# Reordering the start and end of attention, the branch to the general path, and weight splitting at four places of a fused attention and mixture kernel

**Profile.** The page is one execution under the profiler, slowest core; times in us unless marked ns, Lnnn a source line. Parts: engine busy times, 40 slices in busy tenths (PEclk is TensorE's granted clock), DMA queues, the critical chain, the costliest instruction groups (busy, mean ns, idle before and its releaser), DMA issues.

```text
span 1389.8 us, 19871 instructions
## 1 busy us (share of the span) xinstructions
PE 1353.6 (97%) x7329; PEld 1227.1 (88%) x7329; DVE 801.1 (58%) x1455; ACT 619.4 (45%) x1317; POOL 326.9 (24%) x378
## 2 busy tenths in 40 slices
PE   6998999999999999999999999999999999999998
PEld 4777999999987989899898989899898989989897
DVE  7666667657667646464554647564554646455462
ACT  5785344425352526253442626353352625344350
POOL 4452404031403031230403020330303032130300
PEclk9999999999999999999999999999999999999999
DMA  6302212121212122121212131421212122221211
GB/s 235 108 20 63 92 31 84 54 77 46 77 47 76 46 82 77 57 79 55 92 46 77 46 91 47 129 84 46 91 46 76 48 89 76 61 92 31 76 32 61
DMA packets 44066, 98.73 MB, mean 71 GB/s; under 512 B 5312, under 2 KB 8384, under 8 KB 43968
## 3 DMA queue, kind: packets, MB, share of 16 engines
q1 hardware_dynamic: 43968, 97.42, 22.7%
HBM read 94.26 MB, written 3.15 MB: 70 GB/s over the span
## 4 chain that ended last, share of the span: by engine, by line
PE 83%; DVE 9%; ACT 3%; issue 2%; POOL 2%; DMA 1%; DVEq 0%; SPq 0%; ACTq 0%
PE bank L675 37%; PE bank L740 35%; PE bank L737 6%; DVE up_l L1270 2%; PE bank L553 1%; POOL up_raw L464 1%; DVE hid_l L1317 1%; PE bank L566 1%; DVE hid_h L1315 1%; ACT parts L985 1%; DVE parts L1286 1%; PE bank L586 1%; DMA up_raw<-w_up 1%; ACT prob L842 1%; PE bank L597 1%
## 5 line engine op out<-in xcount | busy, mean ns | idle before, releaser
L675 PE MATMUL bank<-xc_h,up_h 128*128 128x384 f32 x1120 | 377.2, 337 | 6.5 <-ACT bank L974 2.9
L675 PE MATMUL bank<-xc_h,up_l 128*128 128x384 f32 x1120 | 375.7, 335 | 0.0
L675 PE MATMUL bank<-xc_l,up_h 128*128 128x384 f32 x1120 | 375.6, 335 | 0.0
L740 PE MATMUL bank<-down_h,hid_h 128*128 128x512 f32 x768 | 300.1, 391 | 1.9 <-DVE down_l L1275 1.9
L740 PE MATMUL bank<-down_h,hid_l 128*128 128x512 f32 x768 | 300.4, 391 | 0.0
L740 PE MATMUL bank<-down_l,hid_h 128*128 128x512 f32 x768 | 300.2, 391 | 0.0
L464 POOL TENSOR_TENSOR up_raw<-up_raw 128x256 f32<-128x256 f32 x80 | 79.8, 998 | 908.2 <-DMA up_raw<-w_up 908.2
L1270 DVE TENSOR_TENSOR up_l<-up_raw,up_h 128x512 fp32r<-128x512 f32 (+1 forms) x237 | 202.1, 886 | 59.1 <-ACT up_h L912 58.1
L675 PEld LDWEIGHTS bank<-xc_h,up_h 128*128 128x128 f32 x1120 | 210.8, 188 | 14.1 <-issue 5.6
L675 PEld LDWEIGHTS bank<-xc_l,up_h 128*128 128x128 f32 x1120 | 210.7, 188 | 2.8
L675 PEld LDWEIGHTS bank<-xc_h,up_l 128*128 128x128 f32 x1120 | 210.8, 188 | 0.0
(11 more groups left out here) (118 smaller groups left out, 1485.4 us busy)
## 6 DMA issues: line engine op xcount, KB each, us to landing
up_raw<-w_up SPq DMA_DIRECT2D x80, 512.0 KB, 3.7
down_raw<-w_down SPq DMA_DIRECT2D x160, 256.0 KB, 2.7
k_sb<-kT SPq DMA_DIRECT2D x12, 288.0 KB, 4.8
q_sb<-qT SPq DMA_DIRECT2D x12, 256.0 KB, 4.0
v_sb<-v SPq DMA_DIRECT2D x12, 256.0 KB, 4.9
out<-x_sb SPq DMA_DIRECT2D x12, 256.0 KB, 2.6
vg_sb<-vg SPq DMA_DIRECT2D x2, 256.0 KB, 5.5
nraw<-sizes SPq DMA_DIRECT2D x1, 2.0 KB, 3.0
```

What stands on the lines that cost most here:

```text
L675: mm = nc.tensor.matmul(ps[:, 0:HALF], a[quad % UP_BUFS][:, w, k, :], b[x][:, k, :], start=(n == 0 and not add), stop=(n == 5), skip_group ...
L740: mm = nc.tensor.matmul(ps[:], x[a][:, t // 3, t % 3 * P:t % 3 * P + P], w[b], start=start, stop=stop)
```

**Timings so far.**

- median of three runs: 1390.67 us (1390.19 to 1392.24)
- profiled execution: 1391.4 us, its span 1389.8 us
- mean granted clock of PE: 0.996
- busy: PE, PEld: 1353.6 us (97%), 1227.1 us (88%)
- busy: DVE, ACT, POOL: 801.1, 619.4, 326.9 us

**Reference program.**

```python
scores = scale * np.matmul(q, k.transpose(0, 1, 3, 2))      # B=2, H=8, S=768, D=64
keep = is_global | is_local                                # first 8 keys, or the last 96
scores = np.where(keep, scores + bias, -1000000000.0)       # bias = -slope[h] * distance
a = np.exp(scores - scores.max(-1)); a = a / (a.sum(-1) + 1e-09)
x = (a @ v) as [1536, 512]
h = x @ w_in;  x = (h / (1 + exp(-h))) @ w_out             # 512 -> 2048 -> 512
P = exp(x @ w_gate - max), then 8 rounds of row and column scaling
out = sum over e of P[:, e] * (max(x @ w1[e], 0) @ w2[e])   # 8 experts, 512 -> 1024 -> 512
```

**Change tried.** It has six parts.

1. *Start.* POOL makes the flag `general` from `nval` in three steps, where DVE made it in four behind `distances(1)`. PE reads it behind the first four scores and branches there, with `If(wide > 0)` first, so that the whole of the tiled attention stands behind the general path's code; the other engines read it after group 11. `bias0` shrinks to its 128 used columns; of row 1's bias ACT makes heads 2 to 5 in place of 4 to 7.
2. *Rows 0 and 1.* DVE inverts 8 numbers there too; ACT widens row 0 behind the exponentials of group 3, POOL widens row 1.
3. *Casts in attention.* Six casts on ACT (quads 0 and 1) between groups 5 and 10 in place of three; POOL makes the low parts of both.
4. *End of attention.* PE turns the last row's reciprocals before its last `weigh`. DVE inverts and normalises earlier, and splits x slot 5 ahead of its last probability copies. ACT applies `Silu` to one column, splits slots 5 and 6 and then copies.
5. *First block and changes of x.* s = 0 splits quad 2 and one down tile in its first quad, and one or two down tiles in others. Where x changes, the down tiles are split ahead of next+1 and next+2, and SP loads the tile first.
6. *Gate.* Splits of next+1 and next+2 are spread among the rounds, on ACT both middle down tiles go ahead of next+2.

```diff
+        MID_BY_ACT = range(2, 6)
+        NVAL_STEPS = 5
...
                     if s == 0:
-                        next_up(quad + 2)
-                    next_down(tile + 2)
-                    next_down(tile + 3)
+                        for i in (2, 3, 4):
+                            next_up(i)
+                    for j in (2, 3, 4):
+                        next_down(tile + j)
                     if s == 0:
-                        next_up(quad + 3)
-                    next_down(tile + 4)
+                        next_up(quad + 5)
                     next_down(tile + 5)
-                    if s == 0:
-                        next_up(quad + 4)
-                    next_up(quad + 5)
+                    if s > 0:
+                        next_up(quad + 5)
                     for j in range(3):
+                        if s + 1 in turns:
+                            next_down(tile + 6 + j)
                         next_up(quad + 6 + j)
-                        next_down(tile + 6 + j)
+                        if s + 1 not in turns:
+                            next_down(tile + 6 + j)
...
+                pool.wait_ge(step, NVAL_STEPS)
+                then(nc.gpsimd.tensor_scalar(beyond[:, 0:1], nval[:, 1:2], 1.0, None, ALU.is_lt), beyond_ready)
+                then(nc.gpsimd.tensor_scalar(beyond[:, 1:2], nval[:, 0:1], float(G), beyond[:, 0:1], ALU.is_gt, ALU.add), beyond_ready)
+                nc.gpsimd.tensor_scalar(general[:], nval[:, 1:2], float(P + 1), beyond[:, 1:2], ALU.is_gt, ALU.add).then_inc(general_ready, 1)
...
+                widen(1)
+                sum_up(0)
+                sum_up(1)
+                pack(2)
+                widen(2)
+                low_up(0)
+                pack(3)
+                widen(3)
+                pack(4)
+                widen(4)
+                low_up(1)
+                pack(5)
+                widen(5)
                 pool.wait_ge(general_ready, 1)
                 wide = pool.value_load(general[0:1, 0:1], min_val=0, max_val=2)
-                pack(2)
...
-                attend(range(0, 4), QB)
+                attend(range(0, 1), QB)
                 pe.wait_ge(general_ready, 1)
                 wide = pe.value_load(general[0:1, 0:1], min_val=0, max_val=2)
-                attend(range(4, FIRST), QB)
-                with pe.If(wide < 1):
-                    attend(range(FIRST, LAST + 2), ROWS, {LAST: first_p1}, {LAST + 1: lambda: p5(0, 0)})
-                    first_p6()
                 with pe.If(wide > 0):
-                    attend(range(FIRST, FIRST + 2), QB)
+                    attend(range(1, FIRST + 2), QB)
                     attend_general()
                     open_bank(b_ps[0])
                     p1(0, 0)
                     p5(0, 0)
+                    first_p6()
+                with pe.If(wide < 1):
+                    attend(range(1, LAST), ROWS)
+                    first_p1()
+                    for pair in pairs(LAST - 1, ROWS):
+                        turn(pair)
+                    for pair in pairs(LAST - 2, ROWS):
+                        weigh(pair)
+                    turn_global(ROWS - 1)
+                    p5(0, 0)
+                    spread_rinv(ROWS - 1, ROWS)
+                    for pair in pairs(LAST - 1, ROWS):
+                        weigh(pair)
+                    weigh_global(ROWS - 1)
+                    pe.wait_ge(spread_kept, ROWS)
                     first_p6()
...
+                    elif first:
+                        split_up(2, 0)
+                        split_up(2, 1)
+                    elif s == 0:
+                        split_down(i)
                     elif i < 2:
                         split_down(s * FT + 2 * i)
                     keep_u2(s, i)
                     hidden11(s, i)
                     if i == 2:
                         split_up(quad + 1, 1)
-                    elif s == 0 and i < 2:
-                        split_up(quad + 1, 2)
-                        split_down(2 * i)
-                        split_down(2 * i + 1)
+                    elif first:
+                        split_up(2, 2)
+                        split_down(0)
+                    elif s == 0 and i == 1:
+                        split_down(2)
                     elif i < 2:
                         split_down(s * FT + 2 * i + 1)
                     hidden12(s, i)
@@ -1045,6 +1070,17 @@
                         exp_gate()
                     if i == 2:
                         split_up(quad + 1, 2)
+
+                def gate_down_work(s):
+                    tile, quad = s * FT + DOWN_BUFS, (s + 1) * FP + 1
+                    split_down(tile)
+                    for piece in range(len(PIECES)):
+                        split_up(quad, piece)
+                    split_down(tile + 1)
+                    split_down(tile + 2)
+                    for piece in range(len(PIECES)):
+                        split_up(quad + 1, piece)
+                    split_down(tile + 3)
 
                 def down_work(s):
                     hidden22(s, FP - 1)
@@ -1057,28 +1093,37 @@
                     if turn is not None:
                         split_x(turn, 1)
                     split_up((s + 1) * FP, 2)
+                    if s == GATE:
+                        gate_down_work(s)
+                        return
                     for j in range(DOWN_BUFS, FT):
-                        if turn is not None:
-                            for slot in ((2, 3), (4, 5), (6,), ())[j - DOWN_BUFS]:
+                        if turn is not None and j == DOWN_BUFS:
+                            for slot in (2, 3):
                                 split_x(turn, slot)
-                        split_down(s * FT + j)
+                            split_down(s * FT + j)
+                            for slot in (4, 5):
+                                split_x(turn, slot)
+                            split_down(s * FT + j + 1)
+                        elif turn is not None and j == DOWN_BUFS + 1:
+                            split_x(turn, 6)
+                            split_down(s * FT + j + 1)
+                        elif turn is None or j == FT - 1:
+                            split_down(s * FT + j)
                         if j < DOWN_BUFS + 2:
                             for piece in range(len(PIECES)):
                                 split_up((s + 1) * FP + 1 + j - DOWN_BUFS, piece)
...
+                def widen_first():
+                    act.wait_ge(rinv_step, 2)
+                    nc.scalar.copy(wide_rinv[:], rinv[:].unsqueeze(2).to_broadcast([P, H, HD])).then_inc(widened, 1)
...
+                widen_first()
+                attend(range(4, FIRST), QB, {FIRST - 7 + n: (lambda n=n: split_up(n // 3, n % 3)) for n in range(6)})
                 act.wait_ge(general_ready, 1)
                 wide = act.value_load(general[0:1, 0:1], min_val=0, max_val=2)
-                attend(range(4, FIRST), QB, {FIRST - 3 + piece: (lambda piece=piece: split_up(0, piece)) for piece in range(len(PIECES))})
                 with act.If(wide < 1):
-                    attend(range(FIRST, LAST + 3), ROWS, {FIRST + 4 + slot: (lambda slot=slot: split_x(0, slot)) for slot in range(5)})
-                    last_x()
+                    attend(range(FIRST, LAST), ROWS, {FIRST + 4 + slot: (lambda slot=slot: split_x(0, slot)) for slot in range(5)})
+                    keep_spread(ROWS - 2)
+                    nc.scalar.activation(top[:, 3:4], ones[:, 0:1], ACT.Silu)
+                    split_x(0, 5)
+                    split_x(0, 6)
+                    keep_p1(0, 0)
+                    turned_away(LAST, ROWS)
+                    copy_gprob(ROWS - 1)
+                    keep_p5(0, 0)
+                    keep_spread(ROWS - 1)
...
+                    if row:
+                        dve.wait_ge(widened, row)
                     nc.vector.tensor_scalar(rinv[:], rowsum[:, row % 2, :], 1.0e-9, None, ALU.add).then_inc(rinv_step, 1)
-                    dve.wait_ge(rinv_step, row + 1 + max(row - 2, 0))
-                    if row < 2:
-                        if row:
-                            dve.wait_ge(spread, row)
-                        nc.vector.reciprocal(wide_rinv[:], rinv[:].unsqueeze(2).to_broadcast([P, H, HD])).then_inc(widened, 1)
-                    else:
-                        nc.vector.reciprocal(rinv[:], rinv[:]).then_inc(rinv_step, 1)
+                    dve.wait_ge(rinv_step, 2 * row + 1)
+                    nc.vector.reciprocal(rinv[:], rinv[:]).then_inc(rinv_step, 1)
...
+                def gate_down_work(s):
+                    tile, quad = s * FT + DOWN_BUFS, (s + 1) * FP + 1
+                    split_down(tile)
+                    round_on(3)
+                    split_up(quad, 0)
+                    split_up(quad, 1)
+                    round_on(4)
+                    split_up(quad, 2)
+                    split_down(tile + 1)
+                    round_on(5)
```

(19 more changed lines are left out.)

127 lines of the change are left out of this document (54 added, 73 removed).

**Predicted.** Weights load 88% of the span; PE's losses lie in the first 160 us, three changes of x, the gate and half-clock stretches. Terms 2.8 - 0.3 + 3.4 + 5.6 + 6.0 + 5.2 = 22.7 us gave 1368.0, eight-in-ten range 1363.5 to 1375.

**Effect.** The kernel now needs 1.2% less time.

The changed kernel takes **1373.44 us** (median of four runs, 1372.6 to 1374.01), the kernel before 1390.43 us on the same chip: a ratio of 0.9875 with an interval of 0.9864 to 0.9886. That is 17.0 us less where the forecast, against the median that it was given, had 22.7. The time lies inside the forecast's wide range (1363.5 to 1375) but above the range of its likeliest case (1365 to 1372).

A forecast was written before the change was run, and what follows sets the result against it.

The forecast's parts named there:

- likeliest case: Whole kernel: the forecast itself, all terms as summed, 1368.0 us with a range of 1365 to 1372; chance 0.61.
- stalls move: Rival at the changes of x and gate: half of both terms comes back, 5.6 us lost, 1373.6; chance 0.17.
- start, to group 6: Start of attention: narrow reciprocals and regained clock less the early branch's cost, 2.8 us saved, bounds 0 to 4.5.
- middle: Groups 6 to 23: extra ACT casts and flag reads mostly hidden by PE's work, 0.3 us lost, -1 to +0.3.
- end of attention, to P2: End of attention: P6's wait and the branch ahead of P2 go, 3.4 us saved, bounds 2 to 4.
- first block, to the first down tile: From P2 to s = 0's first down tile: most stalls and half clock go, 5.6 us saved, 3.5 to 6.2.
- hidden rows at s = 0's down tiles: Down tiles: no gain in the forecast itself; +0.5 us in a rival where more comes back, 1365, chance 0.10.
- changes of x: Three changes of x: PE's wait for down tile 6's low part goes, 6.0 us saved, bounds 4 to 6.1.
- gate: Gate's block: waits of sums over tokens and the half clock behind them go, 5.2 us saved, 3 to 5.6.
- the flag off DVE, the bias tables: Start: the four flag steps leaving DVE (0.95 us) give nothing, because DVE then waits for PE.
- rows 0 and 1, with the clock: Start: narrow reciprocals shorten row 0's stall by 1.5, row 1's by 2.7, half clock 1.1; 5.3 us saved.
- the early jump, with the clock: Start: PE's early taken branch delays group 1 by 1.8 us and may lose 0.7 us of clock.

The follow-up runs named there:

- experiment 9: Kernel with PE's flag read behind group 3 and jump behind P6, plus rows 0 and 1 as before (512-wide reciprocals on DVE): 1373.27 us.
- experiment 1: Changed kernel with PE's flag read behind group 3 and the jump over the general path back behind P6 (the late jump): 1369.36 us.
- experiment 3: Changed kernel with SP waiting for group 1's scores before loading the third query block and everything after it: 1370.25 us.
- experiment 4: Changed kernel with SP holding only the gate's and first up and down weights until group 1's scores: 1372.91 us.
- Experiment 5: Changed kernel with ACT's widening of row 0 ahead of group 3's exponentials instead of behind them: 1369.98 us.
- experiment 8: Changed kernel without the one-column Silu in front of slot 5's cast: 1372.84 us.
- Experiment 6: Changed kernel with POOL's sum for quad 4 held until DVE has finished the first three quads of s = 0: 1371.78 us.
- experiment 7: Changed kernel with the old orders on ACT, DVE and SP's loads at the changes of x and in the gate: 1382.81 us.
- experiment 2: Changed kernel with PE's flag read and jump behind group 7 in place of group 0: 1373.05 us.

**Why the forecast was right, and where it was off.**

**The size.** 18.0 us of span came, 22.7 us were forecast. The time, 1373.44, is the figure of the forecast's rival *stalls move* (1373.6), but by other losses: the stalls that this rival had come back did not, and the missing 4.7 us stand at the start (3.7) and in the first block (1.7), with 0.7 gained beyond the forecast elsewhere. That the figure is the rival's is chance. The start's term lies outside its own bounds (0 to 4.5); the total stayed in the range because the other terms held. By its own terms, from the starts of the same work in both traces:

| term | forecast | seen | from |
|---|---|---|---|
| start, to group 6 | +2.8 | -0.9 | 32.28 to 33.20 |
| middle | -0.3 | -0.2 | the turn behind group 23's scores, 99.68, now 100.78 |
| end of attention, to P2 | +3.4 | +3.7 | 116.45 to 113.87, and the 1.1 lost |
| first block, to the first down tile | +5.6 | +3.9 | 31.55 us, now 27.65 |
| hidden rows at s = 0's down tiles | none (+0.5 in a rival) | +0.5 | wait at the down tiles 1.26, now 0.78 |
| changes of x | +6.0 | +5.9 | 1.85, 1.85 and 2.2 |
| gate | +5.2 | +5.1 | 452.01 to 436.16, less the 10.8 before it |

**Start: three steps.** Group 6 opened at 32.28 before, 31.56 in experiment 9, 28.04 in experiment 1 and 33.20 in the changed kernel:

| step | forecast | seen |
|---|---|---|
| the flag off DVE, the bias tables | 0 | +0.7 |
| rows 0 and 1, with the clock | 1.5 + 2.7 + 1.1 = +5.3 | 0.7 + 2.8 + 0 = +3.5 |
| the early jump, with the clock | -1.8 - 0.7 = -2.5 | -5.2 |

Experiment 9's first load came 0.3 us late (its first scores at 5.99, for 5.69 with the late jump), so the first step is rather 1.0 and the second 3.2.

**Start: the step that failed most is the price of the jump.** The forecast took the branch's 3.60 us and added "0 to 1.5 us more" for full transfers. It was 2.9 us more: 6.54 us. Group 1's scores came at 13.30, where the forecast's jump ended at 10.9 to 12.4, and not after 14, which was the mark set for being wrong. The 0.7 us that it charged for a clock lost behind the jump did not come: PE stood for 6.67 us and every stretch from 8 to 24 us was at 1.00. So all of the 5.2 us is time. Experiments 3 and 4 show the cause: 3.42 us with the loads held, 6.48 us when only the weights are. The forecast had the full transfers before it (a share of 1.05) and gave them half their price. The Trainium skill (Runtime: NRT & Kernel Launch, Instruction fetch mechanics) has a taken branch to a page not held wait for a fetch by DMA. The branches here agree with a fetch that shares the transfers with the loads: 3.4 to 3.8 us at a DMA share of 0.03 to 0.33, 4.05 at 0.54, and 6.3 to 6.5 at 1.05.

**Start: row 0 and the clock.** The forecast counted 1.1 us back for the half clock behind the old stall. It came at another place, since the stall did not go: PE still waited 2.05 us for ACT's widening. The forecast had seen that wait, with 1.5 us of row 0's stall removed and not more, and yet credited the clock in full. The 1.5 was too much as well: 0.7 by experiment 9. (Group 4 stands 1.4 us earlier with the late jump, 19.41 against 20.83, but half of that is the flag's step.) Row 1's 2.67 came, as 2.8. Experiment 5 takes the wait away, and the clock stays up.

**The end of attention** came as laid out: no wait ahead of P6, none ahead of P2, three table loads where they were put. ACT in order of time:

```profile
105.17 1.28 ACT L1142 ACT_TABLE_LOAD   x1
...
110.54 1.28 ACT L934 ACT_TABLE_LOAD   x1
...
113.59 1.28 ACT L1007 ACT_TABLE_LOAD   x1
```

The Trainium skill (ScalarE: Activation LUTs, What ACT_TABLE_LOAD costs) adds a drain of some 1380 ns to each load. By it the term would have been 2.0; 3.7 were seen, and without two of the loads nothing changes (experiment 8). In these rows each load stands for 1.28 us alone: the next ACT instruction starts 0.02 us behind the first (106.47) and 0.01 behind the second (111.83).

**First block: a term mis-sized.** The mechanism held, and the 3.21 us of the earlier trace rows became 1.67. The forecast left "up to 0.5" at the second quad "as POOL's sums for quad 4 fall there": right place, right cause, a third of the size. The 0.43 us that it took over from s = 1, at P6 of the fourth quad, came as 0.68, and P4 of the first quad waited 0.33 where it had 0.2. Its sum also takes off 0.5 us for the two P4 waits that it put at 0.2 and 0.5; with both, the term would have been 5.4. Experiment 6 shows the price of the sum on DVE's side: 1.9 us more for four instructions. The trace of before had the means: DVE's two pieces took 1.55 us at 125.42, mostly ahead of POOL's sum, and two smaller ones 2.33 us in POOL's company at 236.40; the same 128x384 cast took 0.36 us at 123.68 and 0.90 at 126.89, with POOL's sum from 126.33.

**Changes of x and gate** came within 0.2 us: no row of PEld has a wait behind tile 5 or at the fourth and fifth sum. The rival that half of this would come back did not come. That the gate's half clock was part of the saving was true of the profile that the forecast read; experiment 7 has the stalls without it, so some 1.4 us of that term belong to that execution rather than to the order (the gate costs 3.7 us more in experiment 7, by starts, where it cost 5.1 before).

**What to carry to other kernels.**

A jump costs what its fetch costs at that moment, less the work that the engine has in its queue: put it where the engine has queued work ahead and the transfers are quiet, not where the program happens to know the flag. Before moving it, ask how much of its stall is its own: here 1.1 of the 1.80 us came from a wait ahead of it and left with that wait. When a stall is shortened and not removed, don't credit what followed from it, the clock above all. Where an order gives DVE just enough room, look at what POOL runs beside it, and take DVE's durations from a row with POOL busy.

**What was not expected of the hardware.**

The taken branch over the general path lasted 3.39 us at 106.0, 3.42 at 6.8 beside held loads, 4.05 at 35.0, and 6.54 at 6.6 beside a DMA share of 1.05. The granted clock fell to half behind a PE wait of 2.03 to 2.05 us in experiment 1 and in the changed kernel, but not behind 2.05 and 2.06 us in experiments 2 and 3, nor behind 3.04 us in the gate of experiment 7. It did not fall behind the jump's 6.67 us in the changed kernel, and it did behind the jump's 3.93 us in experiment 2. Nor is it the kernel alone: experiment 3 had a mean clock of 1.000 in two executions and 0.998 in three, and the kernel before ran from 0.994 to 0.998 in one series, with spans of 1393.6 to 1385.3 us. What decides it stays open; no run here varied it alone. DVE's 128x384 cast took 0.35 us alone and 0.89 beside POOL's additions. The Trainium skill (GPSIMD Engine Reference, 1. Specifications) has the two engines contend for their SBUF interfaces; the rows of experiment 6 agree, though it gives no price.
